# Remainders of the output weights on GpSimd, two norms on ScalarE, and a new order of VectorE's work at the start of a kernel's last stage

### What does this kernel compute?

```python
def _moe2_ref(x, w_in, w_out, g_ln):          # x (1536, 512), w_in (512, 1024), w_out (1024, 512)
    h = x @ w_in
    h_max = np.max(h, axis=-1, keepdims=True)
    e = np.exp(h - h_max)
    sm = e / (np.sum(e, axis=-1, keepdims=True) + 1e-09)
    solu = h * sm
    mu = np.mean(solu, axis=-1, keepdims=True)
    var = np.mean((solu - mu) ** 2, axis=-1, keepdims=True)
    ln = (solu - mu) / np.sqrt(var + 1e-06) * g_ln
    return (ln @ w_out).astype(np.float32)
```

### Which lines change?

The remainders of chunks 3 to 7 of `w_out` are taken by GpSimd instead of VectorE, and ScalarE scales these chunks in place before it takes their high parts, as it did for chunks 0 to 2. The norms of tiles 0 and 1 are applied by ScalarE (`first_normal`) from a scale and a bias that VectorE computes (`affine`). In `second_pair` VectorE's work is in another order: `second_up(1)` stands before the statistics of tile 0, those of tile 1 stand after `early_right(1)`, and `ln_lo_part(0)` stands amid them. On TensorE `up(1, 3)` stands before `turn_ln(0)`, and on GpSimd the sums of x for pair 2 stand between the two powers of pair 0. The waits on `wout_ready` are taken by half.

```diff
@@ GpSimd
-            for c in range(WOUT_SOON):
-                pool.wait_ge(wouthi_ready, c + 1)
-                pool.sem_inc(pool_waited, 1)
-                nc.gpsimd.tensor_tensor(wout_lo(c), wout_raw(c), f32(wout_hi(c)), ALU.subtract).then_inc(wout_ready, 1)
+            def wout_los(*chunks):
+                for c in chunks:
+                    pool.wait_ge(wouthi_ready, c + 1)
+                    pool.sem_inc(pool_waited, 1)
+                    nc.gpsimd.tensor_tensor(wout_lo(c), wout_raw(c), f32(wout_hi(c)), ALU.subtract
+                                            ).then_inc(wout_ready, 1)
+
+            wout_los(0, 1, 2)
...
             for q in range(2):
                 x2_sums(q)
                 x2_los(q)
+            wout_los(3, 4, 5, 6)
             for q in range(DUOS):
                 spread(2 * q)
+                if q == 0:
+                    wout_los(7)
+                    x2_sums(2)
                 spread(2 * q + 1)
+                if 0 < q < DUOS - 2:
+                    x2_sums(q + 2)
                 if q + 2 < DUOS:
-                    x2_sums(q + 2)
                     x2_los(q + 2)
@@ TensorE
             def turn_ln(s):
-                pe.wait_ge(ln_ready, s + 1)
+                if s < 2:
+                    pe.wait_ge(first_ln_ready, s + 1)
+                else:
+                    pe.wait_ge(ln_ready, s - 1)
...
-                        if s == 0:
-                            pe.wait_ge(wout_ready, WOUT_SOON)
-                            pe.wait_ge(wout_split, FC - WOUT_SOON)
                         if s == 1:
                             pe.wait_ge(acc_written, TILES * LAST + 5)
+                    if s == 0:
+                        pe.wait_ge(wout_ready, (half + 1) * FC // 2)
...
                 up(q, 4)
+                up(q, 3)
                 if q == 1:
                     turn_ln(0)
-                up(q, 3)
-                if q == 1:
                     mix(LAST, 4, 1, 1, GROUPS - 1)
@@ ScalarE
+            def wout_hi_parts(*chunks):
+                for c in chunks:
+                    scale_wout(c)
+                for c in chunks:
+                    wout_hi_part(c)
...
+            def first_normal(s):
+                m = s % 2
+                act.wait_ge(affine_ready, s + 1)
+                nc.scalar.activation(ex[:, m], ex[:, m], ACT.Identity, bias=stats[:, m, 8:9], scale=stats[:, m, 7:8]
+                                     ).then_inc(first_ln_ready, 1)
...
             x2_his(0, 0)
-            act.wait_ge(y_done, TILES * LAST)
-            for c in range(WOUT_SOON, FC - 3):
-                wout_hi_part(c)
             x2_his(0, 1)
-            for c in range(FC - 3, FC):
-                wout_hi_part(c)
             for q in range(DUOS):
                 early, late = 2 * q, 2 * q + 1
                 if q < DUOS - 1 and q != 1:
                     x2_raws(early + 2)
-                up_keep(q)
+                if q != 1:
+                    up_keep(q)
...
                     x2_his(q + 1, 0)
+                if q == 0:
+                    act.wait_ge(y_done, TILES * LAST)
+                    wout_hi_parts(3, 4)
...
                 if q == 1:
+                    first_normal(0)
                     ln_hi_part(0)
                 if q < DUOS - 1:
                     x2_his(q + 1, 1)
+                if q == 1:
+                    first_normal(1)
+                    ln_hi_part(1)
+                if q == 0:
+                    wout_hi_parts(5)
+                exp_h(early)
                 if q == 0:
                     x2_raws(early + 4)
-                exp_h(early)
-                if q == 1:
-                    ln_hi_part(1)
+                    up_keep(1)
                 exp_h(late)
+                if q == 0:
+                    wout_hi_parts(6)
+                    wout_hi_parts(7)
@@ VectorE
             for t in range(4):
                 add_up(LAST, t, 1, E - 1)
-                if t == 1:
-                    wout_lo_part(3)
-                    wout_lo_part(4)
-                if t == 3:
-                    wout_lo_part(5)
-                    wout_lo_part(6)
-                    wout_lo_part(7)
...
             def second_pair():
                 solu_part(0)
                 late_left(1)
+                shares(0)
+                second_up(1)
+                left_moments(0)
                 moments(0)
+                third_up(1)
+                affine(0)
+                early_right(1)
                 solu_part(1)
-                second_up(1)
-                normal(0)
-                third_up(1)
+                shares(1)
+                left_moments(1)
+                ln_lo_part(0)
                 moments(1)
-                early_right(1)
-                ln_lo_part(0)
-                normal(1)
+                add_up(LAST, 4, 1, E - 1)
+                affine(1)
                 fourth_up(1)
-                add_up(LAST, 4, 1, E - 1)
                 early_left(1)
```

More of the change, by code:

```diff
@@ L378, in attention_experts_solu_kernel @@
         wout_ready = sem("wout_ready")
-        wout_split = sem("wout_split")
         p_done = sem("p_done")
@@ L401, in attention_experts_solu_kernel @@
         rstd_ready = sem("rstd_ready")
+        affine_ready = sem("affine_ready")
+        first_ln_ready = sem("first_ln_ready")
         ln_ready = sem("ln_ready")
@@ L1275, in wout_hi_part @@
             def wout_hi_part(c):
[L1276 to L1281, removed]
+                act.wait_ge(wout_scaled, c + 1)
+                nc.scalar.activation(wout_hi(c), wout_raw(c), ACT.Copy).then_inc(wouthi_ready, 1)
+            def wout_hi_parts(*chunks):
[3 more added lines that the diff above has]
+                    wout_hi_part(c)
             keep(LAST - 1, 2)
@@ L1302, in _ @@
             act.wait_ge(wout_loaded, 32)
-            for c in range(WOUT_SOON):
-                scale_wout(c)
-            for c in range(WOUT_SOON):
-                wout_hi_part(c)
+            wout_hi_parts(0, 1, 2)
             relu_hi(LAST, 3, 1)
@@ L1690, in _ @@
                 attend_wide()
[L1692 to L1698, removed]
             def halve(a, i):
@@ L1751, in late_left @@
                 dve.wait_ge(up_kept, q + 1)
+                at_least(dve, max_ready, 2 * q)
                 negated(q, 2, 1, 0, u[:, 0])
@@ L1803, in solu_part, with shares, left_moments @@
                 nc.vector.tensor_tensor(e, h2_at(s), e, ALU.mult).then_inc(solu_ready, 1)
+            def shares(s):
+                st = stats[:, s % 2]
+                dve.wait_ge(e_ready, s + 1)
+                link(nc.vector.tensor_scalar(st[:, 2:3], st[:, 1:2], 1e-9, None, ALU.add))
+                link(nc.vector.reciprocal(st[:, 3:4], st[:, 2:3]))
+                link(nc.vector.tensor_scalar(st[:, 4:5], st[:, 3:4], st[:, 3:4], None, ALU.mult))
+            def left_moments(s):
+                m = s % 2
+                dve.wait_ge(solu_ready, s + 1)
+                nc.vector.bn_stats(bn[:, m, 0:6], ex[:, m, 0:HALF]).then_inc(tail_step, 1)
+                linked[0] += 1
             def moments(s):
@@ L1807, in moments @@
                 st, b = stats[:, m], bn[:, m]
[L1808 to L1813, removed]
                 link(nc.vector.bn_stats(b[:, 6:12], ex[:, m, HALF:F]))
@@ L1818, in moments, with affine @@
                                         ).then_inc(var_ready, 1)
-            def normal(s):
+            def affine(s):
                 m = s % 2
@@ L1824, in normal @@
                 link(nc.vector.tensor_scalar(st[:, 7:8], st[:, 3:4], st[:, 6:7], -1.0, ALU.mult, ALU.mult))
-                link(nc.vector.tensor_scalar(st[:, 8:9], mv[:, m, 0:1], st[:, 7:8], -1.0, ALU.mult, ALU.mult))
+                nc.vector.tensor_scalar(st[:, 8:9], mv[:, m, 0:1], st[:, 7:8], -1.0, ALU.mult, ALU.mult
+                                        ).then_inc(affine_ready, 1)
+            def normal(s):
+                m = s % 2
+                st = stats[:, m]
+                affine(s)
+                dve.wait_ge(affine_ready, s + 1)
                 nc.vector.tensor_scalar(ex[:, m], ex[:, m], st[:, 7:8], st[:, 8:9], ALU.mult, ALU.add
@@ L1869, in norms @@
                 solu_part(2 * q)
+                shares(2 * q)
+                left_moments(2 * q)
                 moments(2 * q)
@@ L1872, in norms @@
                 normal(2 * q)
+                shares(2 * q + 1)
+                left_moments(2 * q + 1)
                 moments(2 * q + 1)
```

### What does the profiler show before the change?

How to read it: one execution, slowest core, us unless ns; L and a number is a source line. 1 busy time by engine, 2 the same in 40 slices (tenths; PEclk the granted TensorE clock), 3 DMA queues, 4 the chain that set the end, 5 groups by cost and what they waited for, 6 DMA issues and landing times.

```text
span 749.9 us, 12502 instructions
## 1 busy us (share of the span) xinstructions
PE 741.3 (99%) x3981; PEld 650.8 (87%) x3981; DVE 523.8 (70%) x1041; ACT 218.6 (29%) x413; POOL 344.1 (46%) x327
## 2 busy tenths in 40 slices
PE   9999999999999999999999999999999999999997
PEld 7888899889898998989989898898898877888876
DVE  5677767676666766667666676676769889767772
ACT  5677741111111111111111112111125643433322
POOL 4367546154552535425354253542539955442300
PEclk9999999999999999999999999999999999999999
DMA  9745310100101001010010100000032100000001
GB/s 267 209 125 168 105 31 1 56 29 29 53 4 56 28 28 38 18 56 28 28 30 26 56 28 28 28 28 0 1 112 69 46 0 15 15 29 28 29 15 42
DMA packets 39106, 37.16 MB, mean 50 GB/s; under 512 B 14496, under 2 KB 31904, under 8 KB 39072
## 3 DMA queue, kind: packets, MB, share of 16 engines
q1 hardware_dynamic: 37472, 34.64, 14.8%
q10 hardware_dynamic: 1600, 2.10, 0.8%
HBM read 33.59 MB, written 3.15 MB: 49 GB/s over the span
## 4 chain that ended last, share of the span: by engine, by line
PE 94%; DVE 3%; issue 1%; ACT 1%; DMA 0%; POOL 0%; ACTq 0%; DVEq 0%
PE y_ps L828 35%; PE p_ps L808 31%; PE o_ps L869 5%; PE pT_ps L852 3%; PE s_ps L842 3%; PE out_ps L1073 3%; PE out_ps L1075 3%; PE out_ps L1074 3%; PE up_ps L1045 2%; PE up_ps L1046 2%; PE up_ps L1047 2%; PE lnT_ps L1057 1%; DVE wout_lo_a L1697 1%; PE xt_ps L880 1%; PE xr_ps L969 0%
## 5 line engine op out<-in xcount | busy, mean ns | idle before, releaser
L828 PE MATMUL y_ps<-w2s,hs 128*128 128x512 f32 x1140 | 286.0, 395 | 0.1
L808 PE MATMUL p_ps<-xs,ws 128*128 128x384 f32 x1344 | 255.1, 336 | 0.0
L828 PEld LDWEIGHTS y_ps<-w2s,hs 128*128 128x128 f32 x1140 | 212.3, 188 | 41.0 <-DVE acc L1502 0.7
L808 PEld LDWEIGHTS p_ps<-xs,ws 128*128 128x128 f32 x1344 | 237.5, 188 | 11.0
L1502 DVE SCALAR_TENSOR_TENSOR acc<-y_ps,pr,acc 128x512 f32<-128x512 f32 x178 | 132.9, 748 | 78.5 <-PE y_ps L828 77.7
L1138 ACT ACTIVATE hs<-hs_sum 128x384 fp32r<-128x384 f32 x128 | 67.3, 526 | 352.5 <-DVE hs_sum L1467 233.5
L1486 DVE SCALAR_TENSOR_TENSOR hs<-hs_sum,hs 128x384 fp32r<-128x384 f32 x128 | 97.0, 767 | 4.3 <-ACT hs L1138 2.3
L598 POOL TENSOR_TENSOR ws_sum<-raw_sum 128x256 f32<-128x256 f32 x16 | 11.8, 739 | 146.0 <-PE p_ps L808 146.0
L629 POOL CAST w2s<-raw_sum 128x1024 fp32r<-128x1024 f32 x16 | 16.9, 1055 | 86.1 <-PE y_ps L828 86.1
L1151 ACT ACTIVATE neg_s<-neg_s,row 128x256 f32<-128x256 f32 (+1 forms) x96 | 42.0, 481 | 24.7 <-DVE row L1521 24.6
L1521 DVE CUSTOM_DVE_ANT_0 neg_s<-s_ps,bias 128x256 f32<-128x256 f32 (+1 forms) x92 | 32.8, 398 | 18.9 <-PE s_ps L842 15.6
(11 more groups left out here) (158 smaller groups left out, 963.9 us busy)
## 6 DMA issues: line engine op xcount, KB each, us to landing
raw_sum<-in_w SPq DMA_DIRECT2D x28, 512.0 KB, 3.3
qk<-in_qkW SPq DMA_DIRECT2D x24, 256.0 KB, 3.6
qk<-in_qkW SPq DMA_DIRECT2D x24, 128.0 KB, 3.8
v_sb<-in_v SPq DMA_DIRECT2D x16, 192.0 KB, 3.0
out<-o_sb SPq DMA_DIRECT2D x12, 256.0 KB, 2.0
raw_sum<-in_w ACTq DMA_DIRECT2D x4, 512.0 KB, 7.2
raw_sum<-in_w_in SPq DMA_DIRECT2D x1, 2048.0 KB, 7.9
wout_lo_a_sum<-in_w_out SPq DMA_DIRECT2D x1, 1792.0 KB, 7.6
```

What stands on the lines that cost most here:

```text
L808: mm = nc.tensor.matmul(bank, ws[slot][:, w, part, kk, :], xs[:, 2 * bt + kk, x, part, :], start=(kk == 0 and w == 1 and x == 1), stop=(kk ...
L828: mm = nc.tensor.matmul(mixed_at(s, t), hs[ring][:, h, b, tok], w2s[slot][:, w, f, :], start=(f == 0 and h == 1 and w == 1), stop=(f == 1 ...
```

### What were the times without the change?

| | |
|---|---|
| median of 3 runs | 752.96 us (751.48 to 754.81) |
| profiled execution, its own time | 751.73 us |
| span of the profile | 749.9 us |
| granted TensorE clock | 0.999 |
| TensorE (PE) busy | 741.3 us (99%) |
| VectorE (DVE) busy | 523.8 us (70%) |
| ScalarE (ACT) busy | 218.6 us (29%) |
| GpSimd (POOL) busy | 344.1 us (46%) |

### What was predicted before the run?

TensorE was taken to bound the kernel, busy for 741.3 of 749.9 us. Removing 2.4 us less 0.9 us of new waits gains 1.5 us; from 752.96 us that made 751.4, taken as 751.3 us, range 749.6 to 753.4 us.

### What happened to the run time?

The edit hardly moved the run time (-0.32%).

| | before | changed |
|---|---|---|
| median | 752.25 us (751.48 to 759.02, 21 runs) | 749.24 us (748.69 to 756.02, 21 runs) |
| ratio, 95% interval | 1 | 0.9968 (0.9953 to 0.9983) |
| span and clock, first profile | 749.9 us at 0.999 | 753.9 us at 0.993 |
| span and clock, second profile | | 746.6 us at 1.000 |
| first turning of x to start of last matmul | 155.24 us | 152.81 and 152.76 us |

A forecast was written before the change was run, and what follows sets the result against it.

The forecast's parts named there:

- two waits of TensorE on VectorE: Start of the last stage: TensorE idles 1.28 us before up(0, 5) and 1.14 us before up(1, 4); removing both saves 2.4 us.
- Within 0.5%: Whole kernel: the measured time stays within 0.5% of before, given a chance of 0.91.
- The last step to 751.3 us: Forecast total: 751.4 us was lowered to 751.3 us because two of three earlier runs lie at or below the median.
- The new waits: Before turn_ln(0) and turn_ln(1) in the last stage: TensorE would newly wait about 0.3 and 0.6 us, 0.9 together.
- these norms are hardly earlier: Norms of tiles 0 and 1: they hardly move, while TensorE's work up to their turnings comes 1.3 to 2.4 us earlier.
- GpSimd's longer queue: Ahead of GpSimd's second power: fifth remainder and four sums, about 4.5 us, ending near 624.5; tile 1's statistics end near 625.5.
- Nothing more can come: Rest of the last stage: TensorE runs nearly without gaps, so no gain beyond the 2.4 us removed.
- The way to a loss: GpSimd late with its slowest remainders and powers (1.48 us): both norms wait 2 us each, kernel takes 754.5 us.

### Why the forecast held, and where its sum was off

The change makes the kernel faster because it takes away two waits of TensorE on VectorE at the start of the last stage; by the starts of the matmuls around them they cost 1.57 and 1.49 us. The forecast was 751.3 us, within 0.5% of before, with a gain of 1.5 us as its sum. Measured were 749.24 us against 752.25 us, ratio 0.9968 (0.9953 to 0.9983); applied to the 752.96 us that the forecast started from, the ratio makes 750.6 us, inside the range of 749.6 to 753.4 us, while the median of 749.24 us itself lies 0.4 us below it. The direction and the cause held; the sum was too small in three terms, all to the same side. "Within 0.5%" is 3.8 us wide on either side and held in spite of that. The last step to 751.3 us had no ground: 752.96 less 1.5 is 751.5 and not 751.4, and of three runs two always lie at or below the median.

**The two waits were the right ones.** The forecast said that TensorE waits for a bank held up by VectorE's weight remainders, and for a sum that stands behind one tile's statistics and another's product. In a second profile of the changed kernel, with the clock at 1.000, neither wait exists, the stage starts at the same time as before (590.34 and 590.32 us), and it takes 152.76 us instead of 155.24 us. With the remainders on GpSimd, but the norms and the order of VectorE and TensorE as before, 1.5 of these 2.5 us came. With the sum alone moved in the kernel before it was slower (ratio 1.0032), because tile 0's norm then came 1.0 us later and TensorE stood still for 2.00 us before turning it, and ran 3.4 us behind that at half its clock. The rest of the gain needs the parts together: with the norms back on VectorE the stage took 154.61 us, more than with the remainders alone (153.73 us), and with the turning back ahead of TensorE's product 153.37 us. What the sum's new place is worth when all else of the change stays was not measured.

**What a wait costs was mis-sized.** The forecast added up the idle times, 1.28 and 1.14 us, to 2.4 us. Counted from start to start, the thirty matmuls of pair 0 around the first wait took 8.56 us before (602.82 to 611.38 us) and 6.99 us after; the thirty of pair 1 with the first turning of a normed tile, around the second wait, took 9.26 us before (614.95 to 624.21 us) and 7.77 us after. That is 1.57 and 1.49 us, 3.1 us together. An idle time in the profile begins where a matmul of 0.39 us ends, though the next could have started 0.23 us after its start, and the first matmul after it takes 0.5 us, with the next one 0.33 us behind its start.

**The new waits were smaller than forecast.** Expected were 0.3 us before the first turning of a normed tile and 0.6 us before the second. Measured: none and 0.41 us, the latter 0.6 us by starts. The step that failed is "these norms are hardly earlier". The norm of tile 0, on VectorE in the kernel before:

```profile
620.80 0.81 DVE L1826 TENSOR_SCALAR ex<-ex,stats 128x1024 f32<-128x1024 f32 x1
```

and on ScalarE in the changed kernel's second profile:

```profile
618.82 1.25 ACT L1355 ACTIVATE ex<-ex,stats 128x1024 f32<-128x1024 f32 x1 [1.31 <-DVE stats L1841]
```

It ends 1.54 us earlier, and TensorE comes to it 1.57 us earlier (621.95 and 620.38 us), so no wait is left. Its power starts 1.03 us earlier and takes 0.57 us instead of 1.48 us, since VectorE's product of tile 1 no longer runs beside it; the norm itself takes 0.44 us longer, 1.25 us where the forecast had 1.1 us. Tile 1's norm ends only 0.6 us earlier (627.94 and 627.35 us), and there the wait is. That VectorE's statistics would come last, behind GpSimd's longer queue, was forecast rightly: the four remainders took 6.05 us, the fifth with the four sums of x 5.3 us instead of 4.5 us, yet GpSimd was idle for 1.01 and 1.50 us before its two powers. That VectorE's order held tile 1's norm is shown by a run in which one of its statistics moved into a moment when it waited for ScalarE: the 0.41 us went away and the stage took 152.15 us. With the norms put back on VectorE the kernel took 1.6 us more; they took 1.27 and 1.82 us there, not 0.81 us.

**"Nothing more can come" was wrong.** The forecast looked for gains only where TensorE was idle in the stage. Behind the last matmul another 0.81 us went: from its start to the end of the span 4.35 us before and 3.54 us after. In the kernel before, an 8 KB packet of instructions moved while the last store was on its way, and the store landed after 2.8 us instead of 2.0 us. ScalarE's program is longer in the changed kernel, and its packet came earlier. With nothing but 14 idle instructions added to ScalarE's program in the kernel before, that stretch fell to 3.54 us too, with an unchanged stage (155.26 us). So a quarter of the profiled gain (0.81 of 3.3 us) has nothing to do with what the change is about. In the measured time of that run it is not shown: ratio 1.0000 (0.9984 to 1.0015).

**The sum again**, from rows: 3.1 us for the two waits, less 0.6 us for the new one, makes the 2.5 us by which the stage is shorter; with 0.8 us at the end it is 3.3 us, the difference of the two spans (749.9 and 746.6 us). The measured times of these two executions differ by less, 751.73 and 748.77 us: the time is longer than the span by 1.8 us in the kernel before and by 2.1 us in the changed one, in the median of all their executions. What these 0.3 us are isn't shown.

**The way to a loss** that the forecast named, powers of 1.48 us and waits of 2 us for GpSimd, didn't occur: the powers of tiles 0 and 1 took 0.57 and 0.55 us. Slow powers belong to a moment, not to the operation; in the later pairs the first power still takes 1.46 to 1.53 us. In the last pair, where VectorE multiplied two SBUF operands beside it, the power took 1.53 us; with this product moved behind it, 0.55 us, after the same 16.75 us of idleness. That GpSimd's work doesn't start freely beside VectorE's also costs the other side: the product took 1.95 us beside the remainders and 1.22 us without.

### What carries over to other kernels?

Price a wait of TensorE by the starts of the matmuls around it against the same run of matmuls elsewhere, not by the idle time that is shown. Before moving an operation forward to free TensorE, follow what it pushes back: where the norm's chain came later by one sum, the next wait was 2.00 us, and the kernel became slower, with and without a fall of the clock behind it. Before moving work off an engine, look at what it runs beside: VectorE's norm took 0.81 us in one place and 1.82 us in another. When a change alters the length of an engine's program, compare also the stretch behind the last matmul: an instruction packet amid the last store was worth 0.8 us of the span here.

### What did the hardware show?

- The granted clock fell to a half (1.2 GHz) for 3.4 us behind idle times of TensorE of 2.00 and 2.60 us in the last stage, and in no profile here behind those of 1.3 us or less there. The first cost 1.7 us on top of the wait. In the attention shorter ones were enough: behind a wait of 1.07 us the changed kernel's first profile ran at a half for 10.2 us (0.83 over 30 us is 5.1 us lost), and its stage begins 7.2 us later than in the second profile, which has no such wait.
- GpSimd and VectorE slow each other where both work on SBUF operands: power 0.55 or 1.53 us, sum of x 0.74 or 1.72 us, VectorE's product 1.22 or 1.95 us. VectorE's norm, which reads a single large SBUF operand, took 0.81 us, and 1.27 and 1.82 us beside GpSimd's remainders. The power beside the product ends 0.39 us behind the product's end (724.67 + 1.53 against 724.58 + 1.23 us). The Trainium skill, "SBUF — State Buffer", section "SBUF: two separate sides", says that a VectorE operation with two SBUF inputs and a GpSimd operation that reads SBUF exclude each other for a whole instruction; the traces agree in direction for the product, with the numbers above.
- An 8 KB packet of instructions beside a 256 KB store: 2.8 us to landing instead of 2.0 us. The Trainium skill, "Runtime: NRT & Kernel Launch", section "Instruction fetch mechanics", calls the cost of such a refill "mostly hidden"; here it isn't where the refill meets the last store.
